# Another layout of SBUF: tiles at multiples of 512 bytes

## The chip, the cores and the metric

The kernel runs on one core of a Trainium2 chip. The metric is the device time of one execution in microseconds, from three executions of the kernel before. One more execution was profiled. Offsets are bytes within a partition of SBUF.

## The reference

Three stages follow each other; all data are float32.

```python
# 1: linear attention with decay, q, k, v, alpha: (4, 8, 768, 48)
for t in range(S):
    state = alpha[:, :, t, :, None] * state + einsum('bhd,bhe->bhde', k[:, :, t], v[:, :, t])
    y[:, :, t] = einsum('bhd,bhde->bhe', q[:, :, t], state)
x = y.transpose(0, 2, 1, 3).reshape(3072, 384)
# 2: first MLP, w_in (384, 2048), w_out (2048, 384)
h = x @ w_in
g = maximum(h, 0) + alpha_moe * minimum(h, 0)
x = g @ w_out
# 3: second MLP, w1, w2 (384, 1024), w3 (1024, 1024), w_out (1024, 384)
out = (((x @ w1) * (x @ w2)) @ w3) @ w_out
```

## The kernel before

The 3,072 tokens are 6 tiles of `TOK` = 512. Attention works on 12 units of 256 steps (`UNITS`), each cut into pieces (`PIECES` = 10) in which TensorE, VectorE, GpSimd and ScalarE take turns level by level. `pe_program` first runs the pieces of two units, with the products `w3 @ w_out` between them (`w3_product`, fp32 of 384 columns, 64 of them). Then come the six tiles of the first MLP. A tile has 16 blocks: `h_block` computes 128 rows of h (9 products), `acc_block`, two blocks behind (`LAG` = 2), adds to the three accumulators (9 products). Each of the first five tiles has the pieces of two further attention units at 20 places (`SLOTS`) between its blocks. After the last tile comes the second MLP: 6 tiles of 8 blocks, each an `ab_block` (18 products) and an `out_block` (9).

Accuracy comes from three passes. Weights and activations are each split into a high and a low part of type float32r, and `three_passes` multiplies high by high, high by low and low by high. Every one is a product of 128 x 128 stationary weights with 512 moving columns, and each has its own load of weights:

```python
pe.matmul(o, w[0], x[0], start=first, stop=False)         # L256
pe.matmul(o, w[0], x[1], start=False, stop=False)         # L257
return pe.matmul(o, w[1], x[0], start=False, stop=last)   # L258
```

There is one bank for h. VectorE makes `g` from it in two instructions (L757, L759), ScalarE rounds it to `g_hi` (L952), GpSimd subtracts to `g_lo` (L856). In the second MLP ScalarE copies a (L1016), VectorE multiplies (L796) and makes the low part (L800), ScalarE the high one (L1020). Every transfer is issued by SyncE, in the order in which `sp_program` lists them.

SBUF is laid out by hand. `at` hands out offsets one after another from 16512, rounded up to 32 bytes. `wc_hi` and `wc_lo` lie over the attention tiles (`attention_at`); `a_sb`, `ab`, `ab_hi`, `ab_lo` and `out_sb` lie over `w_in_hi` and `w_in_lo`. Worked out from these lines, the offsets modulo 512 are:

| tiles | before | after |
|---|---|---|
| `ident` | 128 | 0 |
| `stage`, `q`, `k_and_decay`, `k_decayed`, `products`, `v_sets_sb`, `v_rows_sb`, `scores`, `last_scores_or_k_rows`, and `wc_hi`, `wc_lo` | 64 | 0 |
| `state_in0`, `state_in1`, `state_mid` | 416, 160, 416 | 0, 256, 0 |
| `y_last_pair`, `x_new`, `x_hi`, `x_lo`, `w_out2_sb`, `g`, `g_hi`, `g_lo`, `w3_sb`, `x2_out`, `w_in_hi`, `w_in_lo`, `w_out_hi`, `w_out_lo`, and `a_sb`, `ab`, `ab_hi`, `ab_lo`, `out_sb` | 160 | 0 |

The slices of weights and activations that one product reads begin whole multiples of 512 bytes behind the start of their tile. The last byte used is at 228512 before and 228864 after; the limit is 229344.

Of the kernel before, what the change touches and what calls it, by code (L numbers as in the profile page):

```python
# [4 lines left out]
P = 128  # L5
# [5 lines left out]
NB, NH, SEQ, HD = 4, 8, 768, 48  # L11
CHUNK, HALF = 128, 64
PAIRS, CHUNKS = 4, 2
# [24 lines left out]
OUT_CHUNKS = F1 // 2  # L38
WC = 2 * DK * P
X3 = 16  # L40

W3_AT = [0, 0, 0, 0] + [3, 4] * 8
W_IN_AT = {9: 0, 11: 1, 13: 2, 15: 3, 17: 4, 18: 5}
# [24 lines left out]
def build(nc, q, kb, vset, vnat, first, masks, identity, alpha, w_in, w_out, wc, w3t, w_out2, out):  # L68
# [3 lines left out]
    base = [16512]  # L72

    def at(name, shape, dt=F32, where=None):
        size = 1
        for n in shape[1:]:
            size *= n
        size = (size * (1 if dt == U8 else 4) + 31) // 32 * 32
        if where is None:
            where, base[0] = base[0], base[0] + size  # L80
        return nc.alloc_sbuf_tensor_at(name, shape, dt, offset=where), where

    ident, _ = at("ident", [P, P])
    alpha_sb, _ = at("alpha_sb", [P, F1])
    masks_sb, _ = at("masks_sb", [P, MASKED, HALF], U8)
    stage = [at(f"stage{r}", [P, STAGE])[0] for r in range(2)]

    attention_at = base[0]
    qb = [at(f"q{r}", [P, WIDTH])[0] for r in range(2)]
    kb_sb, _ = at("k_and_decay", [P, 2, WIDTH])  # L90
    kw = [at(f"k_decayed{r}", [P, WIDTH])[0] for r in range(2)]
    prod, _ = at("products", [P, WIDTH])
    vsets, _ = at("v_sets_sb", [P, LEVELS, 2, BLOCKS // 2, HD])
    vs, _ = at("v_rows_sb", [P, 2, BLOCKS, HD])
    scores = [at(f"scores{r}", [P, 2, BLOCKS // 2, HALF])[0] for r in range(2)]
    last, _ = at("last_scores_or_k_rows", [P, BLOCKS * ROWS])
    last_scores = last[:, 0:2 * SLOT].rearrange("p (h c s) -> p h c s", h=2, c=BLOCKS // 2)
    ktr = last[:, :].rearrange("p (c a r) -> p c a r", c=CHUNKS, a=PAIRS)
    first_sb, _ = at("first_v_and_k", [P, PAIRS, HD + 1])
    chunk_prod = [at(f"chunk_products{r}", [P, CHUNKS, PAIRS])[0] for r in range(2)]  # L100
    state_in = [at(f"state_in{r}", [P, PAIRS, HD])[0] for r in range(2)]
    state_mid, _ = at("state_mid", [P, PAIRS, HD])
    y3, _ = at("y_last_pair", [P, SPAN])
    x_new, _ = at("x_new", [P, DK, SPAN])

# [5 lines left out]
    w_out2_sb, _ = at("w_out2_sb", [P, F2, DM], where=early)  # L111
# [10 lines left out]
    wo_hi, _ = at("w_out_hi", [P, F1, DM], F32R)  # L122
    wo_lo, _ = at("w_out_lo", [P, F1, DM], F32R)
    assert base[0] <= 229344, base

    wc_hi, _ = at("wc_hi", [P, F2, 2, DK, P], F32R, where=attention_at)
    wc_lo, _ = at("wc_lo", [P, F2, 2, DK, P], F32R, where=attention_at + 4 * F2 * WC)
# [7 lines left out]
    with ctx:  # L135
# [144 lines left out]
        def sp_program(sp):  # L280
# [68 lines left out]
            def move_last_pair(u):  # L349
# [3 lines left out]
                for h in (1, 0):  # L353
                    if h == 0:
                        sp.wait_ge(s_yc, 3 * (u + 1))
                    for k in range(DK):
                        sp.dma_start(x_new[LANE * h + HD:LANE * (h + 1), k, :],  # L357
                                     y3[LANE * h + X3 * k:LANE * h + X3 * (k + 1), :]).then_inc(s_x3, 16)

# [761 lines left out]
```

## Time and profile before

| what | value |
|---|---|
| median of 3 runs | 949.67 us |
| lowest, highest run | 946.7 us, 5002.41 us |
| profiled execution | 945.85 us |
| its span, first to last instruction | 943.7 us |
| mean granted TensorE clock in it | 0.998 |

The profiled execution's own time is longer than its span by what lies ahead of the first instruction and behind the last. The highest run is far away from the other two and is left out of account. PE is TensorE's products, PEld its weight loads, DVE VectorE, ACT ScalarE, POOL GpSimd, SP SyncE. The trace reports a product as lasting from its start to the end of its passage through the array, so products in a row overlap: the distance of their starts is the rate, not their duration.

### The profile page before, as it was taken

Reading aid. Unit: us, or ns where it says so; the run is one execution under the profiler, and the core shown is the slowest. Engines: PE = TensorE matmul, PEld = TensorE weight load, DVE = VectorE, ACT = ScalarE, POOL = GpSimd, SP = SyncE. Lnnn points to the kernel's source line nnn. Section 1 sums busy time; section 2 is a strip of 40 time slices with the busy share of each in tenths; the row PEclk is TensorE's granted clock in tenths of the full one; section 3 lists DMA queues with packets and bytes.
Section 4 is the critical chain, followed back from the end, with each engine's and each line's share of the span. In section 5 each row is a group of like instructions: output and inputs, shape, how many; then the busy total and the mean of one; then the engine's idle time right before and its main releaser. Section 6 shows DMA issues by size and latency. Waiting matters only on the chain.

```text
span 943.7 us, 21489 instructions
## 1 busy us (share of the span) xinstructions
PE 907.4 (96%) x9312; PEld 707.5 (75%) x9312; DVE 407.6 (43%) x534; ACT 264.7 (28%) x449; POOL 301.2 (32%) x296
## 2 busy tenths in 40 slices
PE   5999898999999999999999997999999999999997
PEld 4555676777777777777777775787888888888885
DVE  3253646464636553645465545662223222322221
ACT  2334232332233222322233223322222222222212
POOL 5342655465546554555465422320000000000000
PEclk9999999999999999999999999999999999999999
DMA  9575332232123312331221014210010202020000
GB/s 304 183 239 199 125 106 85 67 112 81 61 66 108 104 48 65 103 106 61 63 86 48 3 38 151 84 34 34 2 66 1 67 1 67 1 68 1 34 1 33
DMA packets 26094, 73.29 MB, mean 78 GB/s; under 512 B 3921, under 2 KB 7697, under 8 KB 24657
## 3 DMA queue, kind: packets, MB, share of 16 engines
q1 hardware_dynamic: 26000, 71.92, 24.1%
q8 instruction: 74, 1.21, 0.5%
q14 instruction: 20, 0.16, 0.1%
HBM read 59.72 MB, written 11.01 MB: 75 GB/s over the span
## 4 chain that ended last, share of the span: by engine, by line
PE 82%; DMA 5%; DVE 5%; SPq 3%; ACT 2%; issue 2%; ACTq 0%; DVEq 0%
PE bank L256 14%; PE bank L258 12%; PE bank L257 12%; PE more_score_banks L256 7%; PE more_score_banks L258 6%; PE more_score_banks L257 6%; PE score_banks L498 5%; PE bank L520 4%; PE score_banks L256 4%; PE score_banks L258 3%; PE score_banks L257 3%; PE bank L555 3%; PE bank L571 2%; SPq L357 2%; DVE g L757 1%
## 5 line engine op out<-in xcount | busy, mean ns | idle before, releaser
L856 POOL TENSOR_TENSOR g_lo<-g,g_hi 128x512 fp32r<-128x512 f32 x96 | 124.2, 1294 | 242.9 <-ACT g_hi L952 242.8
L952 ACT CAST g_hi<-g 128x512 fp32r<-128x512 f32 x96 | 59.6, 621 | 322.0 <-DVE g L759 313.0
L757 DVE TENSOR_SCALAR g<-bank,alpha_sb 128x512 f32<-128x512 f32 x96 | 71.9, 749 | 150.6 <-PE bank L258 150.3
L256 PE MATMUL bank<-x_hi,w_in_hi 128*128 128x512 f32 x288 | 120.6, 419 | 12.2 <-DVE g L759 10.9
L813 POOL TENSOR_TENSOR k_decayed<-k_decayed,products 112x512 f32<-112x512 f32 x72 | 98.3, 1365 | 68.9 <-PE score_banks L498 60.9
L796 DVE TENSOR_TENSOR ab<-a_sb,bank 128x512 f32<-128x512 f32 x48 | 33.1, 689 | 191.4 <-ACT a_sb L1016 191.4
L257 PE MATMUL bank<-x_lo,w_in_hi 128*128 128x512 f32 x288 | 113.6, 394 | 0.0
L258 PE MATMUL bank<-x_hi,w_in_lo 128*128 128x512 f32 x288 | 113.3, 393 | 0.0
L677 DVE TENSOR_TENSOR q<-q,products 112x512 f32<-112x512 f32 x72 | 70.4, 977 | 49.5 <-PE score_banks L498 42.2
L256 PE MATMUL more_score_banks<-g_hi,w_out_hi 128*128 128x512 f32 x192 | 80.1, 417 | 0.0
L1016 ACT COPY a_sb<-score_banks 128x512 f32<-128x512 f32 x48 | 28.2, 587 | 184.9 <-PE bank L258 184.9
L256 PEld LDWEIGHTS bank<-x_hi,w_in_hi 128*128 128x128 f32 x288 | 54.3, 188 | 32.8 <-DVE g L759 16.0
L258 PE MATMUL more_score_banks<-g_hi,w_out_lo 128*128 128x512 f32 x192 | 75.2, 391 | 0.0
L257 PE MATMUL more_score_banks<-g_lo,w_out_hi 128*128 128x512 f32 x192 | 75.1, 391 | 0.0
L759 DVE SCALAR_TENSOR_TENSOR g<-bank,g 128x512 f32<-128x512 f32 x96 | 66.4, 692 | 3.3
L258 PEld LDWEIGHTS bank<-x_hi,w_in_lo 128*128 128x128 f32 x288 | 54.5, 189 | 12.6 <-issue 0.2
L257 PEld LDWEIGHTS bank<-x_lo,w_in_hi 128*128 128x128 f32 x288 | 54.6, 190 | 9.4
L498 PEld LDWEIGHTS score_banks<-q,k_decayed 48*64 48x64 f32 x2112 | 38.2, 136 | 28.6 <-issue 25.0
L878 ACT COPY k_decayed<-k_decayed 112x512 f32<-112x512 f32 x72 | 45.4, 631 | 44.4 <-PE score_banks L498 33.0
L256 PE MATMUL score_banks<-x_hi,wc_hi 128*128 128x512 f32 x144 | 57.4, 399 | 0.0
L256 PE MATMUL bank<-x_hi,wc_hi 128*128 128x512 f32 x144 | 57.4, 399 | 0.0
L258 PE MATMUL score_banks<-x_hi,wc_lo 128*128 128x512 f32 x144 | 56.7, 394 | 0.0
(95 smaller groups left out, 1594.8 us busy)
## 6 DMA issues: line engine op xcount, KB each, us to landing
k_and_decay<-k_and_decay_columns SPq DMA_DIRECT2D x12, 896.0 KB, 5.7
v_sets_sb<-v_sets SPq DMA_DIRECT2D x12, 768.0 KB, 4.6
v_sets_sb<-v_sets SPq DMA_DIRECT2D x12, 576.0 KB, 3.8
q<-q_columns SPq DMA_DIRECT2D x12, 448.0 KB, 3.9
v_rows_sb<-v_rows SPq DMA_DIRECT2D x12, 384.0 KB, 3.2
first_mlp_out<-x_out SPq DMA_DIRECT2D x18, 256.0 KB, 2.5
x_lo<-first_mlp_out SPq DMA_DIRECT2D x6, 768.0 KB, 4.9
out<-out_sb SPq DMA_DIRECT2D x18, 256.0 KB, 2.2
```

Of the source, the lines that this page charges most:

```text
L256: pe.matmul(o, w[0], x[0], start=first, stop=False)
L257: pe.matmul(o, w[0], x[1], start=False, stop=False)
L258: return pe.matmul(o, w[1], x[0], start=False, stop=last)
L498: mm = pe.matmul(banks[HALF * par:HALF * (par + 1), h, HALF * c2:HALF * (c2 + 1)], kk, halves(l, qb[u % 2][lane(h), cols(j)], 1), start=Tr ...
L520: mm = pe.matmul(halves(l, y_bank[par][lane(h), cols(c2)], 1), vsets[steps, l, h, c2, :], score_tile(l)[steps, h, c2, :], start=(l == 0 an ...
L677: dve.tensor_tensor(x, x, f, ALU.mult).then_inc(s_qu, 1)
L757: dve.tensor_scalar(t, h_bank[:, :], 0.0, alpha_sb[:, f:f + 1], ALU.min, ALU.mult).then_inc(s_neg, 1)
L759: dve.scalar_tensor_tensor(t, h_bank[:, :], 0.0, t, ALU.max, ALU.add).then_inc(s_g, 1)
L813: pool.tensor_tensor(dst, src, f.unsqueeze(3).to_broadcast(list(src.shape)), ALU.mult).then_inc(s_ku, 1)
L856: pool.tensor_tensor(g_lo[n % RING][:, :], g[n % 2][:, :], g_hi[n % RING][:, :].bitcast(F32), ALU.subtract).then_inc(s_glo, 1)
L878: act.copy(dst, src).then_inc(s_kr, 1)
L952: act.copy(g_hi[n % RING][:, :], g[n % 2][:, :]).then_inc(s_ghi, 1)
```

## The change

Three edits in the allocation, nothing else. The small tiles that no large product reads (`alpha_sb`, `masks_sb`, `chunk_products`, `first_v_and_k`) move to the front; the running offset is rounded up to 512 behind them; and it is rounded up again ahead of `y_last_pair`.

```diff
+LINE = 512
...
-    ident, _ = at("ident", [P, P])
     alpha_sb, _ = at("alpha_sb", [P, F1])
     masks_sb, _ = at("masks_sb", [P, MASKED, HALF], U8)
+    chunk_prod = [at(f"chunk_products{r}", [P, CHUNKS, PAIRS])[0] for r in range(2)]
+    first_sb, _ = at("first_v_and_k", [P, PAIRS, HD + 1])
+    base[0] = (base[0] + LINE - 1) // LINE * LINE
+    ident, _ = at("ident", [P, P])
     stage = [at(f"stage{r}", [P, STAGE])[0] for r in range(2)]
...
-    first_sb, _ = at("first_v_and_k", [P, PAIRS, HD + 1])
-    chunk_prod = [at(f"chunk_products{r}", [P, CHUNKS, PAIRS])[0] for r in range(2)]
     state_in = [at(f"state_in{r}", [P, PAIRS, HD])[0] for r in range(2)]
     state_mid, _ = at("state_mid", [P, PAIRS, HD])
+    base[0] = (base[0] + LINE - 1) // LINE * LINE
     y3, _ = at("y_last_pair", [P, SPAN])
     x_new, _ = at("x_new", [P, DK, SPAN])
```

## Rows read from the trace of the kernel before

**Rows 1.** The page: span, busy time and instructions, TensorE's clock by slices.
```profile
span 943.7 us, 21489 instructions
...
PE 907.4 (96%) x9312; PEld 707.5 (75%) x9312; DVE 407.6 (43%) x534; ACT 264.7 (28%) x449; POOL 301.2 (32%) x296
...
PEclk9999999999999999999999999999999999999999
```

**Rows 2.** The page: chain that ended last, by engine.
```profile
PE 82%; DMA 5%; DVE 5%; SPq 3%; ACT 2%; issue 2%; ACTq 0%; DVEq 0%
```

**Rows 3.** Windows, TensorE alone: stretch, length, busy (products), clock, DMA share, GB/s.
```profile
8.60:88.40 79.80, 72.93 (x1169) 1.00 0.75 243
88.40:560.00 471.60, 462.16 (x6556) 1.00 0.26 78
560.00:632.00 72.00, 66.19 (x278) 0.98 0.25 79
640.00:943.70 303.70, 298.08 (x1279) 1.00 0.09 29
700.00:800.00 100.00, 100.00 (x431) 1.00 0.10 32
```

**Rows 4.** Timeline of TensorE, first MLP without attention: start, duration, instruction.
```profile
595.65 0.39 PE L256 MATMUL bank<-x_hi,w_in_hi 128*128 128x512 f32 x1
...
598.15 0.39 PE L258 MATMUL bank<-g_hi,w_out_lo 128*128 128x512 f32 x1
```

**Rows 5.** Timeline of TensorE, first MLP behind attention pieces.
```profile
417.77 0.40 PE L257 MATMUL bank<-x_lo,w_in_hi 128*128 128x512 f32 x1
...
419.41 0.39 PE L258 MATMUL bank<-x_hi,w_in_lo 128*128 128x512 f32 x1
...
421.30 0.39 PE L257 MATMUL more_score_banks<-g_lo,w_out_hi 128*128 128x512 f32 x1
...
422.91 0.39 PE L258 MATMUL bank<-g_hi,w_out_lo 128*128 128x512 f32 x1
```

**Rows 6.** Timeline of TensorE, second MLP: an `ab` and an `out` block.
```profile
900.28 0.40 PE L256 MATMUL bank<-x_hi,wc_hi 128*128 128x512 f32 x1
900.52 0.39 PE L257 MATMUL bank<-x_lo,wc_hi 128*128 128x512 f32 x1
...
902.38 0.40 PE L256 MATMUL more_score_banks<-ab_hi,w_out_hi 128*128 128x512 f32 x1
...
904.47 0.40 PE L256 MATMUL score_banks<-x_hi,wc_hi 128*128 128x512 f32 x1
```

**Rows 7.** Chain in order of time: the w3 products of one stretch.
```profile
33.66 2.60 PE bank L571 x8
```

**Rows 8.** Groups by form: busy us, mean ns, idle before and what ended it.
```profile
L257 PE MATMUL bank<-x_lo,w_in_hi 128*128 128x512 f32 x288 | 113.6, 394 | 0.0
L258 PE MATMUL bank<-x_hi,w_in_lo 128*128 128x512 f32 x288 | 113.3, 393 | 0.0
...
L856 POOL TENSOR_TENSOR g_lo<-g,g_hi 128x512 fp32r<-128x512 f32 x96 | 124.2, 1294 | 242.9 <-ACT g_hi L952 242.8
...
L757 DVE TENSOR_SCALAR g<-bank,alpha_sb 128x512 f32<-128x512 f32 x96 | 71.9, 749 | 150.6 <-PE bank L258 150.3
...
L759 DVE SCALAR_TENSOR_TENSOR g<-bank,g 128x512 f32<-128x512 f32 x96 | 66.4, 692 | 3.3
```

**Rows 9.** Waits of TensorE: us in total, times, longest.
```profile
PEld bank L256 <- DVE g L759: 16.0, 14, 3.8
PE bank L256 <- DVE g L759: 10.9, 10, 3.4
```

**Rows 10.** Groups by form, ScalarE's casts.
```profile
L952 ACT CAST g_hi<-g 128x512 fp32r<-128x512 f32 x96 | 59.6, 621 | 322.0 <-DVE g L759 313.0 <-PE bank L258 9.0
...
L924 ACT CAST w_out_hi<-stage 128x768 fp32r<-128x768 f32 x8 | 6.7, 839 | 4.7 <-DMA stage<-w_out 4.7
...
L919 ACT CAST w_in_hi<-stage 128x1024 fp32r<-128x1024 f32 x6 | 6.3, 1055 | 0.0
```

**Rows 11.** Transfers: count, KB each, median us from issue to landing.
```profile
v_sets_sb<-v_sets SPq DMA_DIRECT2D x12, 768.0 KB, 4.6
...
x_lo<-first_mlp_out SPq DMA_DIRECT2D x6, 768.0 KB, 4.9
```

## Prediction

> **What bounds the kernel now.** I read first the busy shares and the slices of the page [rows 1], to see which engine has no slack and at which clock it runs: TensorE is busy in 907.4 of 943.7 us, and its clock stands at the upper level, 2.4 GHz, practically throughout (0.9 or more in every slice). The chain that ended last agrees: 82% of it is TensorE, 5% DMA [rows 2]. So a change of layout moves the time by what it does to the rate at which TensorE takes its products, and by little else. Then the windows [rows 3]: 79.8 us of start, with the DMA engines 0.75 busy; 471.6 us of the first MLP with attention pieces between its blocks; 72 us without attention, where the first MLP ends; 303.7 us of the second MLP, in which TensorE is idle for 5.6 us only. VectorE, ScalarE and GpSimd work in the shadow of this.
>
> Next the distance between products, since a busy TensorE is not one at its peak. Starts in the timeline give it. Both MLPs consist of 3,024 products of 512 columns: 1,728 in the first (6 tiles x 16 blocks x 18), 1,296 in the second (6 x 8 blocks x 27: 18 `ab`, 9 `out`). At 2.4 GHz 512 columns are 213.3 ns. No stretch reaches that:
> - First MLP, far from attention: 595.65 to 598.15 is 11 starts, 227.3 ns each [rows 4].
> - First MLP behind an attention piece: 417.77 to 419.41 is 7 starts and 421.30 to 422.91 another 7, together 232.1 ns each [rows 5].
> - Second MLP, `ab` block: 900.28 to 902.38, 9 starts, 233.3 ns; `out` block: 902.38 to 904.47, 9 starts, 232.2 ns [rows 6]. The window 700 to 800 says the same: 431 products in 100.0 busy us, 232.0 ns [rows 3].
> - The w3 products (fp32, 384 columns, two records for each of the 64 calls) run at two cycles a column and record: eight records in 2.60 us, 325 ns against 320 by the clock [rows 7]. They read tiles which are just as crooked (160 bytes past a multiple of 512) and lose only 5 ns.
>
> So 14 to 20 ns of each 512-column product are neither columns nor clock nor a wait (the groups show no idle time before the passes L257 and L258 [rows 8]), and only products which read four bytes a cycle have them. Something in how the operands arrive costs them. That is what the layout can touch.
>
> **The change, part by part.** No instruction, wait, queue or transfer is added, removed or moved. Only the offsets differ. Before, everything that the first MLP reads or writes begins at 160 modulo 512; the attention tiles, `stage` and `wc_hi`, `wc_lo` at 64. Afterwards all of them begin at 0 (`state_in1` at 256). Row strides inside the tiles are multiples of 512 bytes for all operands of the big products, so each of their operands moves to 0 modulo 512 too.
>
> *The big products.* Two things change for them at once. First the absolute place: 160 is 32 bytes past a multiple of 64, so a moving row of 2,048 bytes touches 33 pieces of 64 bytes, and the aligned one 32. Second the place of stationary against moving operand: in the first MLP and in `out` both sit at 160, in `ab` at 64 against 160; afterwards all pairs agree. The trace has one comparison: the pair of equal offsets settles at 227.3 ns, the unequal one at 233.3 ns [rows 4, 6]. The step is 6 to 7 ns; 16 columns, which are 64 bytes of float32, are 6.7 ns. I read this as the unit in which TensorE is held up, and take the undisturbed 227 as two units above 213.3 and `ab` as three. Alignment should remove the unit of the 33rd piece, leaving 220 ns for every pair. This is an inference from the step, not a row; the ends are 213.3 ns (every hold-up gone) and no gain at all.
>
> At 220 ns: in the first MLP 100 of the 192 nine-product blocks stand next to an attention piece (5 tiles x 20 slots) and 92 do not, so the mean is (100 x 232.1 + 92 x 227.3) / 192 = 229.8 ns, and 1,728 x 9.8 ns = 16.9 us. Not all of it reaches the end. `h_block` waits for VectorE's `g` (one bank): its two instructions take 749 + 692 ns, against a cover of nine `acc` products, 9 x 220 = 1.98 us after the change. That still covers when VectorE is free, but it isn't in up to 10 + 14 of the 96 cases [rows 9], where the wait and not the product rate ends last. A quarter is therefore charged: 12.7 us remain. Second MLP: 864 x (233.3 - 220) = 11.5 us, 432 x (232.2 - 220) = 5.3 us; its blocks wait for two blocks back, so everything counts. GpSimd's `g_lo` (1.29 us) and ScalarE's `g_hi` (0.62 us) [rows 8] have two blocks of lag, over 8 us, and stay hidden. Sum 12.7 + 11.5 + 5.3 = 29.5 us. With all hold-ups gone (213.3): 0.75 x 28.5 + 17.3 + 8.2 = 46.9 us.
>
> *Small and half-rate products* (attention, transposes, w3): taken at 0. The w3 products lose 5 ns where the big ones lose 14, so at most 128 records x 5 ns = 0.6 us is there to be had; the attention ones are narrower and likewise fp32. Cover: none needed, they are on the path as they are.
>
> *Elementwise tiles.* ScalarE's cast of 512 columns from offset 160 takes 621 ns, of 768 and 1,024 columns from `stage`, at 64, 839 and 1,055 ns [rows 10]: one straight line (0.84 ns a column, 190 ns fixed), so the offset isn't in it. They are hidden anyway. Taken at 0.
>
> *Transfers.* 768 KB land in 4.6 us at offset 64 (`v_sets_sb`) and 4.9 us at 160 (`x_lo`) [rows 11], 6% apart at most. DMA has 5% of the chain, 47 us; 6% of that is 3 us either way. I take 0, since sizes, sources and packets stay; the 3 us go to the range.
>
> By the Trainium skill (TensorE: Matmul & The Clock Gate, the section on how a matmul runs) back-to-back products of 512 columns are 512/2.4 + 2.5, some 216 ns apart, and weight loads use a read port of their own that takes no bandwidth from the running product. The rows contradict the first for this kernel, with 227 to 233 ns; if alignment brought the products to the page's figure, the saving would be an estimated 40 us in place of 29.5. The sum does not use it.
>
> **Forecast.** The profiled execution took 945.85 us (span 943.7 and 2.15 us around it). 945.85 - 29.5 = 916 us, its own range 899 to 928. The median shown, 949.67, is 0.4% above that execution, and the lowest run, 946.7, 0.1%; I stay with the profile's base.
>
> **Rivals.**
> *Only the relation counts* (0.26). The two streams of TensorE get in each other's way by their relative place. For it: equal offsets 227, unequal 233; and the gap drifts from 232 to 227 within some nine products behind an attention piece, as two streams falling into step would, not as a fixed count of pieces. Against: it leaves 14 ns unexplained. Then the first MLP stays, `ab` gains 6.0 ns x 864 = 5.2 us and `out`, which is never given time to settle, 4.9 ns x 432 = 2.1 us: 7.3 us, 938.5 us.
> *The offset is not seen at all* (0.14): the change doesn't do what it is made to do, and 233 against 227 comes from something else in `ab`. For it: casts and w3 products show no effect of the offset. Time 946 us. The Trainium skill (SBUF — State Buffer, "Who interferes with whom") has TensorE wait for no other engine on its SBUF ports, and what was said of its two ports points to this case as well; the trace bears it out for the elementwise engines only.
> *Full coincidence hurts* (0.14). With all streams starting at the same place of a 512-byte period, stationary and moving read meet more often than at 160 or 64. Place: every big product. The widest single distance inside a settled block is 0.24 us [rows 6]; with 238 ns in all products: (238 - 229.8) x 1,728 + 4.7 x 864 + 5.8 x 432 = 20.7 us, 967 us. It decides the result if the mean over the 3,024 exceeds its present 231 ns at all; over 2% is lost from 237 ns on (19 us / 3,024 = 6.3 ns). Against: equal offsets did better than unequal ones so far.
>
> **How the numbers follow.** Forecast 0.46, then 0.26, 0.14, 0.14. A measurement of this kernel can tell about 2% from no change. Faster by over 2% (below 927 us): nearly all of the first case and a little of the second, 0.48. Within 2%: the second and third and some of the fourth, 0.42. Slower: the rest of the fourth, 0.10. The range reaches from the end of full speed, with its 0.04 beyond, over both cases near no change with their 3 us of transfers: 900 to 950 us, leaving out some 0.15 in all.
>
> **What would show it.** The distance of starts in the timeline, since it is free of waits: 220 or less everywhere confirms the step; 227 in `ab` and in the first MLP alike is the relation; 227 and 233 as before is no effect; over 234 the last rival. Behind attention pieces the first distances should fall too. Busy time of TensorE should drop by about as much as the span, and GpSimd's, VectorE's and ScalarE's means stay. The wait of `h_block` for `g` should grow by some 4 us in all; if it grows by more, the first MLP gives back more than a quarter. I am wrong if the 64-byte unit is only a coincidence of two averages: it rests on one step of 6 ns between products that differ in operands as well as in offset.

## The result and the profile after

Over 20 executions each, the changed kernel took 939.48 us in the median (935.28 to 946.91), the kernel before 948.88 us (944.93 to 953.7, leaving out the one run far away from the others). The ratio is 0.991, with a 95% interval of 0.9889 to 0.993: 0.9% faster, some 8.5 us (the two medians lie 9.4 us apart). 916 us was forecast; the range of 900 to 950 held the time, but the gain is about 0.3 of the 29.5 us forecast. The time lies close to that of the rival "only the relation counts", 938.5 us.

The profiled execution of the changed kernel took 942.52 us, with this page (the lines that answer to [rows 1]; lines of the code move by three, so L259 to L261 are the passes L256 to L258):

```profile
span 940.4 us, 21489 instructions
...
PE 903.8 (96%) x9312; PEld 710.9 (76%) x9312; DVE 406.4 (43%) x534; ACT 264.8 (28%) x449; POOL 302.5 (32%) x296
...
PEclk9999899999999999999999999999999999999999
```

The span is only 3.3 us shorter than before. The second MLP says more. Its timeline (start, duration, instruction) answers to [rows 6]:

```profile
900.00 0.39 PE L259 MATMUL more_score_banks<-ab_hi,w_out_hi 128*128 128x512 f32 x1
...
902.04 0.39 PE L259 MATMUL score_banks<-x_hi,wc_hi 128*128 128x512 f32 x1
...
904.08 0.39 PE L259 MATMUL bank<-x_hi,wc_hi 128*128 128x512 f32 x1
```

The nine products of the `out` block take 2.04 us, nine of the `ab` block 2.04 us: 226.7 ns each, where they were 232.2 and 233.3. The windows of TensorE alone (stretch, length, busy and number of products, clock, DMA share, GB/s) answer to [rows 3]:

```profile
644.00:940.40 296.40, 290.70 (x1281) 1.00 0.09 30
700.00:800.00 100.00, 100.00 (x443) 1.00 0.09 32
```

Between 700 and 800 us 443 products are under way, where it was 431. For the length of the second MLP the view of one line of the code is better (count, shortest/median/longest ns, first and last start), first of before, then of after:

```profile
L257 PE MATMUL score_banks<-x_lo,wc_hi x144: 392/392/399, 631.8 to 931.3; 128*128 128x512 f32 x144
```
```profile
L260 PE MATMUL score_banks<-x_lo,wc_hi x144: 389/389/389, 636.4 to 928.1; 128*128 128x512 f32 x144
```

From the first to the last of these it is 299.5 us before and 291.7 us after: 7.8 us shorter. And the durations became equal, 389 ns in every one of the 144.

The first MLP, which answers to [rows 4], stayed as it was. Undisturbed, 595.64 to 598.37 is 12 starts, 227.5 ns:

```profile
595.64 0.39 PE L261 MATMUL bank<-x_hi,w_in_lo 128*128 128x512 f32 x1
...
598.37 0.39 PE L261 MATMUL bank<-g_hi,w_out_lo 128*128 128x512 f32 x1
```

One place is not the whole stage. Taking all starts in the timeline that lie less than 0.30 us apart, the mean distance between 86 and 560 us, where attention pieces interrupt the first MLP, is 229.7 ns before and 229.8 ns after; between 640 and 940 us, in the second MLP, it is 232.8 and 226.7 ns. So the distances behind attention pieces did not fall either.

The waits for `g` stand at 15.8 and 10.6 us, against 16.0 and 10.9 [rows 9]; the casts and `g` at the same means, 621, 749 and 691 ns [rows 8, 10]; 768 KB land in 4.8 us at offset 0 (`v_sets_sb`) and 4.9 us (`x_lo`) [rows 11].

```profile
L760 DVE TENSOR_SCALAR g<-bank,alpha_sb 128x512 f32<-128x512 f32 x96 | 71.9, 749 | 154.8 <-PE bank L261 154.5
...
L762 DVE SCALAR_TENSOR_TENSOR g<-bank,g 128x512 f32<-128x512 f32 x96 | 66.4, 691 | 3.3
L955 ACT CAST g_hi<-g 128x512 fp32r<-128x512 f32 x96 | 59.6, 621 | 325.3 <-DVE g L762 316.3 <-PE bank L261 9.0
```

Why does the span show 3.3 us and not 7.8? This execution had its clock at 0.993 in the mean, the profiled one of before at 0.998, and the second MLP began 4.6 us later. The timeline of the first MLP shows where the clock was low, first behind an idle stretch of 3.06 us:

```profile
99.21 1.13 PE L501 MATMUL score_banks<-q,k_decayed 48*64 48x64 f32 x32 [3.06 <-DVE scores L690]
...
102.14 0.63 PE L261 MATMUL bank<-x_hi,w_in_lo 128*128 128x512 f32 x1
102.57 0.63 PE L259 MATMUL bank<-x_hi,w_in_hi 128*128 128x512 f32 x1
...
104.28 0.63 PE L260 MATMUL bank<-x_lo,w_in_hi 128*128 128x512 f32 x1
```

Products are 427 ns apart here: the lower level, 1.2 GHz. From the first small product behind the idle stretch to the first product with `g` it is 5.87 us (99.21 to 105.08), where it was 3.59 us (98.71 to 102.30) before, 2.3 us more. In the kernel before the same idle stretch, 3.05 us, was followed by the full clock. The window from 100 to 105 us has a granted clock of 0.50 here and 1.00 before:

```profile
100.00:105.00 5.00, 5.00 (x56) 0.50 0.19 69
```

A second such place follows at 152.56 us, behind 2.66 us of idle time: nine products some 425 ns apart, 3.85 us to the next attention piece. Before, these nine took 2.29 us, at the full clock, though the idle time ahead of them was 2.88 us. The two places make 3.9 of the 4.6 us.

Between executions the time goes with the mean clock in the same way: of the 21 executions of before which ran beside the experiments, the two at clock 0.998 took 944.55 and 945.37 us, the two at 0.988 took 952.83 and 954.15 us. Of the changed kernel the two at 0.998 took 935.28 and 936.78 us. At equal clock, by these pairs, it is 8.9 us. The second MLP accounts for some 8 us of it.

### The profile page after: what moved, and what is told of

Read it like the earlier page. It is cut to its first block, busy times and chain, and to the rows that moved or that the text cites. A ratio compares the mean times of both kernels' runs of the same rounds, so it can differ in the third digit from the quotient of the medians.

```text
span 940.4 us, 21489 instructions
## 1 busy us (share of the span) xinstructions
PE 903.8 (96%) x9312; PEld 710.9 (76%) x9312; DVE 406.4 (43%) x534; ACT 264.8 (28%) x449; POOL 302.5 (32%) x296
## 4 chain that ended last, share of the span: by engine, by line
PE 82%; DMA 5%; DVE 5%; SPq 3%; ACT 3%; issue 2%; ACTq 0%; DVEq 0%
PE bank L259 14%; PE bank L260 12%; PE bank L261 12%; PE more_score_banks L259 7%; PE more_score_banks L261 6%; PE more_score_banks L260 6%; PE score_banks L501 5%; PE bank L523 4%; PE score_banks L259 3%; PE score_banks L261 3%; PE score_banks L260 3%; PE bank L558 3%; PE bank L574 2%; SPq L360 2%; DVE g L760 1%
## 5 line engine op out<-in xcount | busy, mean ns | idle before, releaser
L259 PE MATMUL bank<-x_hi,w_in_hi 128*128 128x512 f32 x288 | 122.0, 424 | 11.6 <-DVE g L762 10.6
L260 PE MATMUL bank<-x_lo,w_in_hi 128*128 128x512 f32 x288 | 115.1, 400 | 0.0
L261 PE MATMUL bank<-x_hi,w_in_lo 128*128 128x512 f32 x288 | 114.4, 397 | 0.0
L259 PE MATMUL more_score_banks<-g_hi,w_out_hi 128*128 128x512 f32 x192 | 80.2, 418 | 0.0
L259 PEld LDWEIGHTS bank<-x_hi,w_in_hi 128*128 128x128 f32 x288 | 55.0, 191 | 32.2 <-DVE g L762 15.8
L260 PE MATMUL more_score_banks<-g_lo,w_out_hi 128*128 128x512 f32 x192 | 75.1, 391 | 0.0
L261 PE MATMUL more_score_banks<-g_hi,w_out_lo 128*128 128x512 f32 x192 | 75.1, 391 | 0.0
L261 PEld LDWEIGHTS bank<-x_hi,w_in_lo 128*128 128x128 f32 x288 | 55.4, 192 | 13.3 <-issue 0.4
L260 PEld LDWEIGHTS bank<-x_lo,w_in_hi 128*128 128x128 f32 x288 | 55.3, 192 | 9.6
L259 PE MATMUL score_banks<-x_hi,wc_hi 128*128 128x512 f32 x144 | 56.0, 389 | 0.0
L260 PE MATMUL score_banks<-x_lo,wc_hi 128*128 128x512 f32 x144 | 56.0, 389 | 0.0
L261 PE MATMUL score_banks<-x_hi,wc_lo 128*128 128x512 f32 x144 | 56.0, 389 | 0.0
```

## The experiments

Two of the seven runs isolate the change in the whole kernel, one turns the cost on in the first MLP, and four run products alone.

**1. Only `wc` moved.** Nothing is aligned to 512; the second MLP's weights merely get the offset of the activations, 160.

```diff
-    wc_hi, _ = at("wc_hi", [P, F2, 2, DK, P], F32R, where=attention_at)
-    wc_lo, _ = at("wc_lo", [P, F2, 2, DK, P], F32R, where=attention_at + 4 * F2 * WC)
+    wc_hi, _ = at("wc_hi", [P, F2, 2, DK, P], F32R, where=attention_at + 96)
+    wc_lo, _ = at("wc_lo", [P, F2, 2, DK, P], F32R, where=attention_at + 96 + 4 * F2 * WC)
```

> The kernel before, with wc_hi and wc_lo alone moved by 96 bytes, from 64 to 160 modulo 512, so that they agree with the activations; nothing is aligned to 512. Relation theory: ab and out blocks fall to 226.7 ns, the second MLP is 7.8 us shorter, ratio 0.991 to 0.992 against before, as the whole change. Place theory: no change, 1.000.

Measured: 940.86 us, ratio 0.9915 (0.9887 to 0.9944) over 10 executions. Its windows:

```profile
700.00:800.00 100.00, 100.00 (x443) 1.00 0.10 32
```

443 products as in the changed kernel. These two tensors give the whole gain of the change as far as 10 executions can tell; the alignment of everything else gives nothing that can be measured.

**2. `wc` moved back.** The same edit the other way, in the changed kernel: `attention_at + 64`, so that `wc` is at 64 and the activations are at 0.

> The changed kernel, with wc_hi and wc_lo alone moved back to 64 modulo 512 while the activations stay at 0. Relation theory: a difference of 64 instead of 96; if any difference costs, the second MLP is at 232 to 233 ns again and the ratio against before is 1.000; if only odd multiples of 32 cost, it stays at 226.7 ns and 0.991. Place theory (64-byte pieces): wc at 64 is as aligned as at 0, so 0.991 as well.

Measured: 946.2 us, ratio 0.9972 (0.9948 to 0.9996) over 12 executions.

```profile
700.00:800.00 100.00, 100.00 (x433) 1.00 0.09 32
```
```profile
899.91 0.40 PE L261 MATMUL score_banks<-x_hi,wc_lo 128*128 128x512 f32 x1
...
902.02 0.39 PE L261 MATMUL bank<-x_hi,wc_lo 128*128 128x512 f32 x1
...
904.09 0.39 PE L261 MATMUL bank<-ab_hi,w_out_lo 128*128 128x512 f32 x1
```

The `ab` products are at 234 ns again (2.11 us for nine), although `wc` at 64 is as aligned to 64 bytes as at 0. The `out` products are at 230 (2.07 us for nine), below the 232 to 233 expected, and the ratio stays a little under 1.000. Alignment to 64 bytes is not what helps; the difference counts.

**3. The first MLP set apart.** In the changed kernel its weights are moved 96 bytes away from what they are multiplied with.

```diff
+    base[0] += 96
     wi_hi, wi_hi_at = at("w_in_hi", [P, DK, FF1], F32R)
```

> The changed kernel with w_in_hi, w_in_lo, w_out_hi, w_out_lo (and the tiles laid over them) 96 bytes further, so that in the first MLP stationary and moving operands lie 96 apart, while ab and out keep equal offsets. Relation theory: settled distances in the first MLP rise from 227 to 234 ns, mean over its 1,728 products from 230 to 234, some 6 to 8 us longer than the changed kernel, ratio 0.997 to 1.000 against before; second MLP unchanged at 226.7 ns. Theory that only the second MLP is sensitive, since the first one is disturbed by attention anyway: no difference from the changed kernel, 0.991.

Measured: 948.8 us, ratio 1.0007 (0.9987 to 1.0027) over 10 executions, where the changed kernel had 0.991: some 9 us given back. Lines L260 to L262 are the three passes here.

```profile
625.07 0.40 PE L262 MATMUL more_score_banks<-g_hi,w_out_lo 128*128 128x512 f32 x1
...
629.99 0.40 PE L262 MATMUL bank<-g_hi,w_out_lo 128*128 128x512 f32 x1
```
```profile
700.00:800.00 100.00, 100.00 (x437) 1.00 0.11 35
```

4.92 us for 21 starts are 234.3 ns, where the undisturbed first MLP had 227.5; between 86 and 560 us the mean, taken as above, is 234.1 ns, where it was 229.8. The first MLP is as sensitive as the second. The expectation missed one thing: the second MLP slowed down too, to 437 products per 100 us, though stationary and moving operands agree within its `ab` pairs (both at 0) and within its `out` pairs (both at 96). From 901.78 us on, the first nine `ab` products take 2.07 us (230.0 ns each), the next nine 2.04 (226.7), the nine `out` products 2.09 (232.2). Going from one offset to another costs something as well, though each pair agrees in itself.

**4. All offsets, products alone.** 36 products in a row for each of 64 pairs; nothing of the reference is computed.

```python
for j in range(36):
    a, b = ((0, 0), (0, 1), (1, 0))[j % 3]
    pe.matmul(bank, w[wc][:, a, :], x[xc][:, b, :], ...)   # 128 x 128, 512 columns
```

> Only products, none of the reference is computed: float32r, 128 x 128 stationary, 512 moving columns, 36 in a row for each pair of offsets; moving tiles at 0, 64, 160 and 256 modulo 512, stationary tiles at 0 to 480 in steps of 32. Relation theory: the settled distance of starts depends on the difference of the two offsets alone, 227 ns at equal offsets for all four moving tiles, 233 ns at 64 against 160, and 64 against 64 is as good as 0 against 0. Place theory (aligned is better in itself): the column of moving tile 0 is better than that of 160 at every difference. No effect of offsets: all 64 pairs give the same distance.

The timeline merges each pair into a row: start, duration, number. The distance is the start of the next row less its own, by 36. `x_a`, `x_c`, `x_f` are moving tiles at 0, 64, 160; `w_a` to `w_p` stationary ones at 0, 32, ... 480.

```profile
81.61 8.33 PE L67 MATMUL bank<-x_a,w_i 128*128 128x512 f32 x36
89.78 8.55 PE L67 MATMUL bank<-x_a,w_j 128*128 128x512 f32 x36
...
165.05 8.33 PE L67 MATMUL bank<-x_c,w_c 128*128 128x512 f32 x36
173.22 8.55 PE L67 MATMUL bank<-x_c,w_d 128*128 128x512 f32 x36
...
298.77 8.57 PE L67 MATMUL bank<-x_f,w_c 128*128 128x512 f32 x36
307.18 8.41 PE L67 MATMUL bank<-x_f,w_d 128*128 128x512 f32 x36
...
323.82 8.33 PE L67 MATMUL bank<-x_f,w_f 128*128 128x512 f32 x36
331.99 8.55 PE L67 MATMUL bank<-x_f,w_g 128*128 128x512 f32 x36
```

64 with 64, 160 with 160 and 0 with 256 take 8.17 us alike, 226.9 ns; 64 with 160, the pair of `ab` before, 8.41 us, 233.6 ns. Worked out in the same way from the rows of the moving tile at 0, the distance by the difference, stationary less moving:

| difference, bytes | 32 | 64 | 96 | 128 | 160 | 192 | 224 | 256 |
|---|---|---|---|---|---|---|---|---|
| ns a product | 233.1 | 233.3 | 233.9 | 232.5 | 233.3 | 228.9 | 233.1 | 226.9 |

Differences of 288 to 480 repeat the row, and the moving tiles at 64, 160 and 256 give the same numbers by the difference. So the place alone does nothing, and in steps of 32 bytes the pattern has a period of 256 bytes.

**5. Other forms of product.** The same loop with other shapes and types.

> Only products, none of the reference is computed: at equal offsets and at a difference of 32 bytes, with 128, 64 and 32 stationary columns, 512, 384 and 256 moving ones, 64 rows, and bfloat16. If the 13 ns above 213.3 come from the weight load meeting the running product, they shrink with the number of stationary columns (about half at 64, a quarter at 32) and stay 13 ns at 384 and 256 moving columns. If they come from the moving stream alone (four bytes a cycle), they shrink with the moving columns (10 ns at 384, 7 at 256) and not with the stationary ones. bfloat16 should lose less than float32r in both, 2 to 5 ns, as the fp32 products at half rate do.

`x_r` with `w_r` are float32r at equal offsets, with `w_s` 32 bytes apart; `x_b` with `w_b` bfloat16.

```profile
25.97 8.44 PE L69 MATMUL bank<-x_r,w_r 128*64 128x512 f32 x36
34.25 8.49 PE L69 MATMUL bank<-x_r,w_s 128*64 128x512 f32 x36
42.58 8.49 PE L69 MATMUL bank<-x_r,w_r 128*32 128x512 f32 x36
50.91 8.75 PE L69 MATMUL bank<-x_r,w_s 128*32 128x512 f32 x36
59.50 6.43 PE L69 MATMUL bank<-x_r,w_r 128*128 128x384 f32 x36
65.76 6.41 PE L69 MATMUL bank<-x_r,w_s 128*128 128x384 f32 x36
72.01 4.48 PE L69 MATMUL bank<-x_r,w_r 128*128 128x256 f32 x36
76.33 4.42 PE L69 MATMUL bank<-x_r,w_s 128*128 128x256 f32 x36
80.68 8.48 PE L69 MATMUL bank<-x_r,w_r 64*128 64x512 f32 x36
...
97.71 7.72 PE L69 MATMUL bank<-x_b,w_b 128*128 128x512 bf16 x35 [0.16 <-issue]
105.27 7.93 PE L69 MATMUL bank<-x_b,w_c 128*128 128x512 bf16 x35
```

Both theories missed in part. At equal offsets and 256 moving columns a product takes 4.32 us / 36 = 120.0 ns, 13.3 ns above its 106.7 by the clock; with 384 columns 6.26 / 36 = 173.9, 13.9 above 160. The extra doesn't shrink with the moving columns, which speaks for something fixed in each product. But it doesn't shrink with the stationary columns either: 64 of them take 8.28 / 36 = 230.0 ns and 32 take 231.4, more than 128 do. bfloat16 takes 7.56 us for 35 distances, 216.0 ns, 2.7 above the clock, within the 2 to 5 expected (the row misses the first of its 36 products). So at equal offsets float32r pays 13 to 14 ns a product at these three column counts, and at 512 columns 15 to 21 where the relation is bad. What these 13 ns are stays open.

The same rows say where the relation counts. 32 bytes apart, 384 columns take 6.25 / 36 = 173.6 ns and 256 columns 4.35 / 36 = 120.8, the same as at equal offsets within 1 ns; within the bfloat16 row 32 bytes apart the distances are 216 ns as well (one of its 36 products is missing from the trace). Of these forms only float32r products of 512 columns gain by equal offsets: 6 ns with 128 stationary columns, 1.4 with 64, 7.2 with 32.

**6. Finer differences, mixed pairs.**

> Only products, none of the reference is computed; 36 in a row for each case. Moving tile at 0, stationary tiles at 0, 32, 4, 8, 12, 16, 20, 24, 28, 48, 240, 248, 252 modulo 512; then pairs in turn: (stationary 0, moving 0) with (32, 32), where each product's own operands agree but the weights loaded during it lie 32 away, and (0 with 32) in turn with (32 with 0), where the own operands differ but the weights loaded meanwhile agree; one stationary and one moving slice again and again; two banks in turn; 480 columns. Theory of the meeting reads (the running product's moving stream against the weight load for the next): own-equal pairs give 233 ns, own-different ones 227 ns. Theory of the own pair: the other way round. If the unit is the 64-byte piece, differences of 4 to 28 are at 227 ns like 0, if every difference costs, they are at 232 or more. Two banks in turn change nothing if the 13.3 ns lie on the reading side.

```profile
29.73 8.53 PE L76 MATMUL bank<-x_a,w_c 128*128 128x512 f32 x36
38.10 8.46 PE L76 MATMUL bank<-x_a,w_d 128*128 128x512 f32 x36
...
113.28 8.33 PE L76 MATMUL bank<-x_a,w_m 128*128 128x512 f32 x36
121.44 0.39 PE L76 MATMUL bank<-x_a,w_a 128*128 128x512 f32 x1
...
129.84 0.40 PE L76 MATMUL bank<-x_b,w_a 128*128 128x512 f32 x1
...
138.36 16.51 PE L76 MATMUL bank<-x_a,w_a 128*128 128x512 f32 x72
154.71 8.56 PE L76 MATMUL bank<-x_a,w_b 128*128 128x512 f32 x36
163.11 7.96 PE L76 MATMUL bank<-x_a,w_a 128*128 128x480 f32 x36
170.91 7.85 PE L76 MATMUL bank<-x_a,w_b 128*128 128x480 f32 x36
```

4 bytes of difference cost as much as 32 (8.37 us, 232.5 ns), 252 are as good as 0 (8.16, 226.7): 64-byte pieces are not the unit. The other differences follow no simple rule: the rows of 8, 240 and 248 bytes give 230.3, 228.6 and 233.1 ns. In turn (0 with 0), (32 with 32), from 121.44 to 129.84, the products are 233.3 ns apart; in turn (0 with 32), (32 with 0), from 129.84 to 138.36, 236.7. The first is what the theory of meeting reads expected, the second contradicts it (227) and the theory of the own pair alike. So neither agreement alone is enough; rows are at 227 where all operands in them agree, the product's own and its neighbour's. One slice for all products and two banks in turn (72 products, 16.35 us) stay at 227.1. With 480 columns, equal offsets are not the best: 7.80 us / 36 = 216.7 ns, and 32 bytes apart some 213.5, since that row is 0.11 us shorter over its 35 distances. By the clock 480 columns are 200 ns.

**7. Behind an interruption.** 32 small fp32 products, then nine of 512 columns, six times at each difference.

> Only products, none of the reference is computed: for each stationary offset (0, 252, 240, 192, 32, 96, 160, 4 against moving 0) six rounds of 32 small fp32 products, as in an attention piece, and nine float32r products of 512 columns behind them. It asks what an interruption costs at each difference. If the settling behind attention is a drift of the two streams into step, difference 0 starts at 232 to 236 ns and reaches 227 within nine, and differences which never settle stay at 232 to 234 with no drift, so their advantage over 0 is small in a nine-product block (under 3 ns each); if the slow start is the same whatever the offsets, every difference loses the same 4 to 5 ns a product more than in its undisturbed run. A difference of 252 (4 bytes less), which stood at 226.6 ns from its first product on, would beat 0 if it also starts faster here.

The starts of two rounds in a row, at equal offsets and at a difference of 32:

```profile
25.38 2.34 PE L75 MATMUL bank<-x_a,w_a 128*128 128x512 f32 x9
...
28.73 2.34 PE L75 MATMUL bank<-x_a,w_a 128*128 128x512 f32 x9
```
```profile
106.31 2.37 PE L75 MATMUL bank<-x_a,w_e 128*128 128x512 f32 x9
...
109.69 2.37 PE L75 MATMUL bank<-x_a,w_e 128*128 128x512 f32 x9
```

In the mean of the last five rounds' starts a round takes 3.36 us at equal offsets and at 240, 3.37 at 4 and 192, 3.38 at 252, 3.39 at 32, 96 and 160. Nine products win some 25 ns by equal offsets behind an interruption, about 3 ns each instead of 6 to 7, as the first of the two expectations had it. So 252 is no better start, and no difference of the eight tried beats equal offsets. Nothing here points to a layout which beats the changed kernel.

## Why the prediction was wrong

*That TensorE's product rate is all the layout can touch*: right. Casts, `g`, transfers and waits stayed within 0.3 us of each other, and experiment 1 gets the same time without alignment.

*That the unequal pair of `ab` costs 6 to 7 ns, and equal offsets undo it*: right. 232.2 and 233.3 became 226.7, worth 864 x 6.6 + 432 x 5.5 = 8.1 us by these two averages; the view of the line gave 7.8 us.

*That alignment removes the unit of the 33rd piece, to 220 ns for every pair*: this step failed. It read the 6.7 ns between two averages as 64 bytes and put two more such units into the 227 of the first MLP. Experiment 4 has 160 with 160 and 256 with 0 in the same 8.17 us; experiment 6 has a difference of 4 bytes cost 5.8 ns. The term of 12.7 us for the first MLP was worth nothing, and those of the second, 11.5 and 5.3 us, were worth 8.1 together. Of the 14 to 20 ns which the prediction set down as what the layout can touch, the 13 ns above the clock stayed in every product. Since the first MLP did not speed up, the quarter charged for the waits for `g` was never put to the test, and those waits did not grow. The prediction itself named the two signs which spoke against it, that distances drift from 232 to 227 behind an attention piece, and that the step rests on one difference; at 0.46 it gave them too little weight.

That the time still lies within 900 to 950 us says little: the range also held no gain at all, and the 928 us at the upper end of the forecast's own range has no sum behind it.

*Of the rivals*, the relation (0.26) is what happened: the first MLP stayed and the second gained. It gave 7.3 us, since it let `out` fall to 227.3 and `ab` by 6.0 ns only; some 8 us were gained there. That 938.5 us lies within 1 us of 939.48 is luck in part: its base of 945.85 us was 3 us under the median of the kernel before, and its gain 1 to 2 us too small. Its picture, two streams which meet, is not shown: experiment 6 contradicts its simplest form, and what goes on in the chip at a bad difference stays open. That coincidence hurts fell with the first rows after, since equal offsets at 0 gave the shortest distance. That the offset is not seen at all fell with experiment 1.

*The Trainium skill* (TensorE: Matmul & The Clock Gate, "What happens when you issue a matmul") has products of 512 columns 216 ns apart. Experiment 5 agrees for bfloat16, 216.0 ns. For float32r experiments 4 and 6 have 226.7 to 226.9 ns at best; there the measurement decides. The same section of the Trainium skill says that loading the next weights takes no read bandwidth from the running product. Experiments 2 to 4 show that the distance depends on where the stationary operand lies, by 6 to 7 ns; whether by way of the weight load, no run shows.

## What to carry to other kernels

Place stationary and moving operands of full-rate float32r products of 512 columns at the same offset modulo 256 bytes, all in the row alike; it is worth 6 to 7 ns of 233 in undisturbed rows and about 3 ns a product where rows are interrupted every nine. A multiple of 512 is not needed. Don't carry it to other forms: with 256 and 384 columns and in bfloat16 a difference of 32 bytes cost nothing, and with 480 columns it was the better one. A difference between two averages is no unit: before a sum rests on it, let one other pair of the trace confirm it, or keep it for the range.

## What was not expected

- Float32r products are 13 to 14 ns over the clock at equal offsets with 256, 384 and 512 columns and 16.7 with 480; bfloat16 2.7.
- At 512 columns a difference of 32 bytes costs 6 ns, at 384 and 256 nothing, and at 480 it saves 3.
- Fewer stationary columns make products of 512 columns slower: 226.7, 230.0, 231.4 ns with 128, 64 and 32, and 238.6 (8.59 us / 36) with 32 at a difference of 32 bytes.
- Which row of nine products precedes matters: with `ab` at 64 against 160, `out` at equal offsets ran at 232.2 ns; it fell to 226.7 when only `ab` was mended.
- Behind the same idle stretch, 3.05 us in one profiled execution and 3.06 us in the other, the granted clock stayed at 1.00 before and was 0.50 after; between 0.998 and 0.988 in the mean lie 8 to 9 us of the kernel before.
